# Gate weights as three bf16 planes, the first expert block turned in halves, expert products ordered high parts first

### Which function is being tuned?

```python
logits = x @ w_gate                       # 1536 rows, 8 experts
expert_idx = np.argmax(logits, axis=1)
logits_shift = logits - logits.max(-1, keepdims=True)
probs = np.exp(logits_shift)
probs /= probs.sum(-1, keepdims=True) + 1e-09
gate_w = probs[np.arange(N), expert_idx]
out = np.zeros((N, D), dtype=np.float32)
for e in range(E):
    mask = expert_idx == e
    xe = x[mask]
    h = np.maximum(xe @ w1[e], 0.0)       # 512 -> 1024
    ye = h @ w2[e]                        # 1024 -> 512
    out[mask] = gate_w[mask, None] * ye
```

### Which lines change?

- The gate weight is split into three bf16 parts, each multiplied into one of the three planes of am once the slot products have used them; twelve bf16 products of 60 columns replace twelve fp32 ones of 20, one reduction adds the three sums, and the fp32 copies of the planes go. These products move behind block 1's hidden products.
- The exponential moves ahead of block 0's relus on ScalarE, and the gate weight's sum and reciprocal ahead of the slot sums on VectorE; one of the three planes is made on ScalarE instead of VectorE.
- Block 0's hidden rows are turned and rounded in two halves; its high products of the first half come before the slot products. Its low part is made after gather_ix.
- In hidden and output products of every block the high-part products come first and the low-part ones last, and each waits only for its own part.

```diff
+            act.wait_ge(shifted_ok, 1)
+            act.activation(expl[:, :, :], shifted[:, :, :], ACT.Exp).then_inc(expl_ok, 1)
             relu(0, 0)
             relu(0, 1)
-            hidden_part(0)
-            act.wait_ge(shifted_ok, 1)
-            act.activation(expl[:, :, :], shifted[:, :, :], ACT.Exp).then_inc(expl_ok, 1)
-
-            act.wait_ge(onehots_ok, 1)
-            act.copy(bmf, bm[:, :, :].rearrange("p (a c) s -> p a c s", a=KD)).then_inc(bmf_ok, 1)
+            act.wait_ge(first_ht_ps, 1)
+            act.copy(hT_hi[:, 0:KD, :], ps[:, 5, :].rearrange("p (a s) -> p a s", s=P)).then_inc(first_hh_ok, 1)
+            act.wait_ge(am_ok, 1)
+            act.activation(am[:, :, 2, :], am[:, :, 0, :], ACT.Copy, scale=row_id[:, 0:1]).then_inc(am_rows_ok, 1)
+            act.wait_ge(ht_ps, 1)
+            act.copy(hT_hi[:, KD:, :], ps[:, 6, :].rearrange("p (a s) -> p a s", s=P)).then_inc(hh_ok, 1)
...
+            TB = [P, NT, MAXB]
+            dve.tensor_tensor(am[:, :, 0, :], bcast(iota20[:, :], 1, TB), bcast(blkf, 2, TB), ALU.is_equal).then_inc(am_ok, 1)
+            dve.wait_ge(am_ok, 1)
+            dve.tensor_tensor(am[:, :, 1, :], am[:, :, 0, :], bcast(where[:, 0, :], 2, TB), ALU.mult)
             dve.tensor_tensor(bm[:, :, :], bcast(iota128[:, :], 1, [P, NT, P]), bcast(within, 2, [P, NT, P]),
-                              ALU.is_equal)
-            TB = [P, NT, MAXB]
-            link(dve.tensor_tensor(am[:, :, 0, :], bcast(iota20[:, :], 1, TB), bcast(blkf, 2, TB), ALU.is_equal))
-            dve.tensor_tensor(am[:, :, 1, :], am[:, :, 0, :], bcast(where[:, 0, :], 2, TB), ALU.mult)
-            dve.tensor_tensor(am[:, :, 2, :], am[:, :, 0, :], bcast(where[:, 1, :], 2, TB), ALU.mult).then_inc(onehots_ok, 1)
-            hidden_part(0)
+                              ALU.is_equal).then_inc(onehots_ok, 1)
+            dve.wait_ge(expl_ok, 1)
+            link(dve.tensor_reduce(den, expl[:, :, :], AX, ALU.add))
+            link(dve.tensor_scalar(den, den, 1e-9, None, ALU.add))
+            link(dve.reciprocal(gatew, den))
...
             dve.tensor_copy(gather_ix[:, 1:MAXB], slotv[:, 1, 1:]).then_inc(ix_ok, 1)
+            hidden_part(0)
...
-            dve.wait_ge(expl_ok, 1)
-            link(dve.tensor_reduce(den, expl[:, :, :], AX, ALU.add))
-            link(dve.tensor_scalar(den, den, 1e-9, None, ALU.add))
-            link(dve.reciprocal(gatew, den))
-            dve.tensor_tensor(amg, am[:, :, 0, :], bcast(gatew, 2, TB), ALU.mult).then_inc(amg_ok, 1)
-
             x_part(1)
+            link(dve.tensor_copy(parts[:, 0, :], gatew))
+            link(dve.tensor_tensor(gatew, gatew, parts[:, 0, :], ALU.subtract))
+            link(dve.tensor_copy(parts[:, 1, :], gatew))
+            dve.tensor_tensor(am[:, :, 1, :], am[:, :, 0, :], bcast(parts[:, 1, :], 2, TB), ALU.mult)
+            link(dve.tensor_tensor(gatew, gatew, parts[:, 1, :], ALU.subtract))
+            link(dve.tensor_tensor(am[:, :, 2, :], am[:, :, 0, :], bcast(gatew, 2, TB), ALU.mult))
+            dve.tensor_tensor(am[:, :, 0, :], am[:, :, 0, :], bcast(parts[:, 0, :], 2, TB), ALU.mult).then_inc(amg_ok, 1)
+
             dve.wait_ge(gate_ps, 1)
-            link(dve.tensor_copy(gates[:, :], ps[:, 7, GATES:GATES + MAXB]))
+            link(dve.tensor_reduce(gates[:, :], ps[:, 7, GATES:GATES + 3 * MAXB].rearrange("p (a b) -> p b a", b=MAXB), AX,
+                                   ALU.add))
...
+            def hidden_half(b, n, slot):
                 at = slice(n * HALF, (n + 1) * HALF)
                 for a in range(KD):
-                    last = thrice(ps[:, 2 + n, :], (xs_hi[:, a, :], xs_lo[:, a, :]),
-                                  (w1s[:, slot, 0, a, at], w1s[:, slot, 1, a, at]), a == 0, a == KD - 1)
+                    for i in range(2):
+                        pe.matmul(ps[:, 2 + n, :], xs_hi[:, a, :], w1s[:, slot, i, a, at], start=a == 0 and i == 0, stop=False)
+                if n == 0:
+                    after(pe, xsl_ok, b + 1)
+                for a in range(KD):
+                    last = pe.matmul(ps[:, 2 + n, :], xs_lo[:, a, :], w1s[:, slot, 0, a, at], start=False, stop=a == KD - 1)
                 last.then_inc(he_ps, 1)
...
-                after(pe, xsl_ok, b + 1)
+                after(pe, xsh_ok, b + 1)
...
+            def out_high(slot, part):
+                for a in part:
+                    for i, w in enumerate((w2_hi, w2_lo)):
+                        pe.matmul(ps[:, 0, :], hT_hi[:, a, :], w[:, slot, a, :], start=a == 0 and i == 0, stop=False)
+
+            def out_low(b, slot):
+                after(pe, hl_ok, b + 1)
+                for a in range(KF):
+                    last = pe.matmul(ps[:, 0, :], hT_lo[:, a, :], w2_hi[:, slot, a, :], start=False, stop=a == KF - 1)
+                last.then_inc(y_ps, 1)
+
             def expert_out(b, j):
...
+                after(pe, w2l_ok, (j + 1) * KD)
+                after(pe, hh_ok, b + 1)
+                after(pe, y_ok, b)
+                slot = bass.ds(j & 1, 1)
+                out_high(slot, range(KF))
+                out_low(b, slot)

             pe.wait_ge(w1l_ok, KD)
-            hidden_half(0, 1)
+            hidden_half(0, 0, 1)
             pe.wait_ge(ohb_ok, 1)
             ranks(NT).then_inc(rank_ps, 1)
-            hidden_half(1, 1)
-            turn_h(0)
-
+            hidden_half(0, 1, 1)
+            pe.wait_ge(hs_ok, 1)
+            transposes(5, lambda a: hs[:, a * P:(a + 1) * P], KD).then_inc(first_ht_ps, 1)
+            pe.wait_ge(hs_ok, 2)
+            transposes(6, lambda a: hs[:, (KD + a) * P:(KD + a + 1) * P], KD).then_inc(ht_ps, 1)
+
+            pe.wait_ge(w2l_ok, KD)
+            pe.wait_ge(gtv_ok, 2)
+            pe.wait_ge(first_hh_ok, 1)
+            out_high(0, range(KD))
             pe.wait_ge(onehots_ok, 1)
+            pe.wait_ge(am_rows_ok, 1)
...
-            pe.wait_ge(w2l_ok, KD)
-            pe.wait_ge(hl_ok, 1)
-            pe.wait_ge(gtv_ok, 2)
-            expert_out(0, 0)
+            pe.wait_ge(hh_ok, 1)
+            out_high(0, range(KD, KF))
+            out_low(0, 0)
             turn_x(1)
-
-            pe.wait_ge(bmf_ok, 1)
-            pe.wait_ge(amg_ok, 1)
-            for i in range(NT):
-                last = pe.matmul(ps[:, 7, GATES:GATES + MAXB], bmf[:, i // (NT // KD), i % (NT // KD), :], amg[:, i, :],
-                                 start=i == 0, stop=i == NT - 1)
-            last.then_inc(gate_ps, 1)

             pe.wait_ge(meta_ok, 1)
             nb = pe.value_load(metai[0:1, 0:1], min_val=NT, max_val=MAXB - 1)
             before = pe.alloc_register("before")
             pe.reg_mov(before, expert_hidden(1))
+            pe.wait_ge(amg_ok, 1)
+            for i in range(NT):
+                last = pe.matmul(ps[:, 7, GATES:GATES + 3 * MAXB], bm[:, i, :],
+                                 am[:, i, :, :].rearrange("p a b -> p (a b)"), start=i == 0, stop=i == NT - 1)
+            last.then_inc(gate_ps, 1)
             turn_x(2)
             turn_h(1)
```

More of the change, by code:

```diff
@@ L102, in attention_gelu_ffn_routed_experts @@
         gates = sb("gates", [P, MAXB])
+        parts = sb("parts", [P, 2, NT], BF16)
+        row_id = sb("row_id", [P, 1])
         slotf = sb("slotf", [P, MAXB])
@@ L161, in attention_gelu_ffn_routed_experts @@
         raw2 = over_xlo[:, :, 0:2 * DM].rearrange("p a (b d) -> p a b d", d=DM)
-        bmf = over_xhi[:, :, FE:FE + (NT // KD) * P].rearrange("p a (c s) -> p a c s", s=P)
-        amg = over_xlo[:, 0:1, FE:FE + NT * MAXB].rearrange("p a (i b) -> p (a i) b", b=MAXB)
         le = over_xlo[:, 3:4, FE:FE + MAXB * E].rearrange("p a (b e) -> p (a b) e", e=E)
-        sel = over_xlo[:, 0:1, FE + NT * MAXB:FE + NT * MAXB + 2 * E * E].rearrange("p a (c b e) -> p (a c) b e", b=E, e=E)
+        sel = over_xlo[:, 0:1, FE:FE + 2 * E * E].rearrange("p a (c b e) -> p (a c) b e", b=E, e=E)
         hs = sbl("hs", [P, FE])
@@ L206, in attention_gelu_ffn_routed_experts @@
             "shifted_ok", "expl_ok", "ohb_ok", "rank_ps", "onehots_ok", "slot_ps", "meta_ok", "ix_ok", "rt"))
-        gtv_ok, first_ohb, first_rank, first_known, bm0_ok, slot0_ps, ix0_ok, bmf_ok, amg_ok, gate_ps = map(sem, (
-            "gtv_ok", "first_ohb", "first_rank", "first_known", "bm0_ok", "slot0_ps", "ix0_ok", "bmf_ok", "amg_ok",
+        gtv_ok, first_ohb, first_rank, first_known, bm0_ok, slot0_ps, ix0_ok, amg_ok, gate_ps = map(sem, (
+            "gtv_ok", "first_ohb", "first_rank", "first_known", "bm0_ok", "slot0_ps", "ix0_ok", "amg_ok",
             "gate_ps"))
         ktv_sb = sem("ktv_sb")
+        first_ht_ps, first_hh_ok, am_ok, am_rows_ok = map(sem, ("first_ht_ps", "first_hh_ok", "am_ok", "am_rows_ok"))
         raw1_in, raw2_in = ([sem(f"raw{i}_in{half}") for half in range(2)] for i in (1, 2))
@@ L447, in _ @@
                       allow_small_or_imprecise_dtypes=True)
+            pool.iota(row_id[:, :], [[0, 1]], base=0, channel_multiplier=1, allow_small_or_imprecise_dtypes=True)
```

(23 more changed lines are left out.)

### What did one profiled run look like?

The page is one execution under the profiler, slowest core; times in us unless marked ns, Lnnn a source line. Parts: engine busy times, 40 slices in busy tenths (PEclk is TensorE's granted clock), DMA queues, the critical chain, the costliest instruction groups (busy, mean ns, idle before and its releaser), DMA issues.

```text
span 596.1 us, 10102 instructions
## 1 busy us (share of the span) xinstructions
PE 551.1 (92%) x3244; PEld 441.4 (74%) x3245; DVE 322.8 (54%) x529; ACT 292.3 (49%) x482; POOL 127.7 (21%) x191
## 2 busy tenths in 40 slices
PE   4976798989998999999999999989999999999984
PEld 3354676778786778788888888867788888888763
DVE  6466865566665664664536667573727122147620
ACT  3486555666665664664444456433535122246420
POOL 4574212222222222210000010002413112123120
PEclk9998999999998997999999999999999999999997
DMA  9989543333434231232431940107915411116200
GB/s 234 222 191 211 142 120 84 85 85 88 116 98 153 82 89 35 76 101 77 143 100 53 354 158 1 70 15 274 362 56 193 165 35 53 35 40 269 85 20 22
DMA packets 88532, 71.41 MB, mean 120 GB/s; under 512 B 34415, under 2 KB 71279, under 8 KB 88496
## 3 DMA queue, kind: packets, MB, share of 16 engines
q1 hardware_dynamic: 85936, 63.34, 36.6%
q0 software_dynamic: 2560, 7.61, 3.6%
HBM read 64.63 MB, written 7.08 MB: 120 GB/s over the span
## 4 chain that ended last, share of the span: by engine, by line
PE 65%; issue 16%; DVE 8%; ACT 6%; POOL 3%; DMA 1%; DVEq 0%; ACTq 0%; POOLq 0%
PE ps L1180 54%; PE ps L1174 5%; PE ps L1357 2%; POOL sc L465 1%; PE ps L1204 1%; ACT ex L584 1%; PE ps L1248 1%; POOL pn L472 1%; PE ps L1228 1%; ACT ex L581 1%; DVE sm L849 1%; DVE w1s L1124 1%; DVE gf L909 1%; DMA kst<-in_k_dram 1%; DVE kT L798 1%
## 5 line engine op out<-in xcount | busy, mean ns | idle before, releaser
L1180 PE MATMUL ps<-xhi,wi_hi 128*128 128x512 f32 x192 | 78.3, 408 | 3.1 <-DVE xlo L825 3.1
L1180 PE MATMUL ps<-wo_hi,g_hi 128*128 128x512 f32 x192 | 78.4, 408 | 0.0
L1180 PE MATMUL ps<-xlo,wi_hi 128*128 128x512 f32 x192 | 76.8, 400 | 0.0
L1180 PE MATMUL ps<-xhi,wi_lo 128*128 128x512 f32 x192 | 76.7, 399 | 0.0
L1180 PE MATMUL ps<-w1s,xs_hi 128*128 (+1 forms) x240 | 75.6, 396 | 1.0 <-DVE xs_lo L1017 1.0
L1180 PE MATMUL ps<-wo_hi,g_lo 128*128 128x512 f32 x192 | 75.2, 392 | 0.0
L1180 PE MATMUL ps<-wo_lo,g_hi 128*128 128x512 f32 x192 | 74.8, 390 | 0.0
L869 DVE TENSOR_TENSOR wo_lo<-wo,wo_hi 128x512 fp32r<-128x512 f32 x48 | 39.8, 830 | 32.1 <-ACT wo_hi L603 31.4
L909 DVE TENSOR_TENSOR gf<-ps,sig 128x512 f32<-128x512 f32 x48 | 33.1, 691 | 42.0 <-ACT sig L642 41.9
L1180 PE MATMUL ps<-w_hi,hT_hi 128*128 (+1 forms) x120 | 49.5, 413 | 3.9 <-DVE hT_lo L1022 3.2
L911 DVE TENSOR_TENSOR g_lo<-gf,g_hi 128x512 fp32r<-128x512 f32 x48 | 33.2, 692 | 33.4 <-ACT g_hi L648 33.4
(11 more groups left out here) (198 smaller groups left out, 1000.0 us busy)
## 6 DMA issues: line engine op xcount, KB each, us to landing
wi<-in_moe_w_in_dram SPq DMA_DIRECT2D x48, 256.0 KB, 3.4
wo<-in_moe_w_out_dram SPq DMA_DIRECT2D x48, 256.0 KB, 2.7
over_xhi<-in_moe_w_dram SPq DMA_DIRECT2D x10, 1024.0 KB, 6.0
over_xlo<-in_moe_w_dram SPq DMA_DIRECT2D x20, 512.0 KB, 6.6
vwin<-in_v_dram SPq DMA_DIRECT2D x20, 192.0 KB, 3.4
kst<-in_k_dram SPq DMA_DIRECT2D x6, 512.0 KB, 5.6
qst<-in_q_dram SPq DMA_DIRECT2D x12, 256.0 KB, 5.4
vst<-in_v_dram SPq DMA_DIRECT2D x6, 512.0 KB, 6.8
```

Source lines behind the costliest of these rows:

```text
L1180: last = pe.matmul(dst, lhs[x], rhs[y], start=start and i == 0, stop=stop and i == 2)
```

### How fast was the old version?

| | before |
|---|---|
| time, median of 3 (lowest to highest) | 598.68 us (598.48 to 599.0) |
| the profiled execution: its time, its span | 597.97 us, 596.1 us |
| mean granted TensorE clock, as a share of full speed | 0.982 |
| PE busy | 551.1 us (92%) |
| DVE busy | 322.8 us (54%) |
| ACT busy | 292.3 us (49%) |
| POOL busy | 127.7 us (21%) |
| chain that ended last | PE 65%, issue 16%, DVE 8%, ACT 6%, POOL 3%, DMA 1% |

### What happened to the run time?

Faster: a run takes 0.54% less time than it did.

| | before | after |
|---|---|---|
| median of 19 runs each, alternating | 599.33 us (597.13 to 603.03) | 596.48 us (593.59 to 599.84) |
| ratio, with its 95% interval | | 0.9946 (0.9928 to 0.9964) |
| the profiled execution: time, span | 597.97 us, 596.1 us | 597.67 us, 595.9 us |
| mean granted TensorE clock | 0.982 | 0.970 |
| PE / DVE / ACT / POOL busy, us | 551.1 / 322.8 / 292.3 / 127.7 | 553.5 / 323.5 / 291.4 / 130.8 |

What follows compares the result with a forecast made beforehand. TensorE was taken as the bound behind the feed-forward stage; 1.4 (tail) + 0.5 (late xs_lo wait) + 0.3 to 0.7 (block 1's hT_lo) + 0.6 (start) gave about 2.9 us, so 595.8 us, range 594.2 to 597.3.

Steps and rivals of the forecast that it cites:

- The end: Last block's expert products: high ones start on the high part alone and cover the low part's subtraction, gaining 1.4 us.
- The late wait for xs_lo: One of two 0.5 us waits for xs_lo goes, since it is wanted only after eight products.
- The start: Block 2 starts only about 0.6 us earlier, first xs_lo wait included, because TensorE waits for its gather.
- another 0.3 to 0.7 at block 1's output products: Block 1's 0.7 us wait for hT_lo goes, clipped by the next gather to 0.3 to 0.7 us.
- metai, the plan of blocks and experts, would come about 1 us later: Routing: hT_lo's subtraction now stands behind the slot products, so metai comes about 1 us later than 403.5.
- the saved 2.3 us of gate products would mostly not arrive: Gate products fall from 2.83 us to about half a microsecond, but later metai and block 2's gather withhold most.
- when TensorE would be ready for block 2's rows: Block 2's start: TensorE would be ready near 411.4 us, ahead of the gathered rows.
- the gather that was forecast to hold it up: Block 2's gather, issued some 0.7 us later, lands near 413.0 us and makes TensorE wait.
- The other side: Later metai delays next weights' splitting ahead of blocks 1 and 2's VectorE work, cancelling the tail: 598.8 us; slower 0.03.

### Why was the prediction right in sum and wrong in its parts?

The forecast was 595.8 us, 2.9 us faster; measured are 0.9946 of before, 3.2 us of 598.68. The main cause of the gain is the order of the expert products: with high parts first and low parts last, and nothing else of the change, the kernel took 0.9938 of before (0.9908 to 0.9968). By trace most of it, 2.7 us, lies in the last block, where 24 products wait for the hidden rows with nothing else to do.

- *The end, forecast at 1.4 us: the right place, half the size.* The forecast took the 1.24 us in which VectorE makes the low part and 0.23 us of issue behind it; the 1.24 went, the 0.23 us stand ahead of the high products as well. The step that failed is that this was the whole price of the wait. TensorE's 2.54 us of idleness also brought its clock down: the granted clock was 0.50 for the next 3.1 us (1.2 instead of 2.4 GHz) and the 24 products took 7.38 us; with 1.28 us of idleness it stayed at 1.00 and they took 5.89. With useless products in the old wait, and the wait itself left as it was, they took 5.89 us too, and the kernel 0.9971 of before. So the end gave 1.24 + 1.49 = 2.7 us. Putting the old order back in the last block of the changed kernel alone cost 2.7 us there by trace, 0.33% (2.0 us) by time. That the clock falls when TensorE has little to do and rises with activity is what the Trainium skill says in "TensorE: Matmul & The Clock Gate", section "What's actually happening"; the traces agree, with granted clocks of 0.50 and 1.00.
- *The late wait for xs_lo, forecast at 0.5 us:* it went. The stretch from block 1's output products to the last block's is 1.99 us shorter, and 1.24 of that is the wait above. Of the 0.75 left, about 0.5 is the late wait; the rest is that block 1's output products, with no wait ahead of them, take 5.62 us instead of 5.88.
- *The start, forecast as a gain of 0.6 us with another 0.3 to 0.7 at block 1's output products: no gain seen.* From the end of the feed-forward layer to block 1's output products the profile of the changed kernel took 40.35 us, that of the kernel before 40.09; the same code scattered by 0.8 to 1.6 us there, so this difference says nothing. The forecast that metai, the plan of blocks and experts, would come about 1 us later was right: 0.91. That the saved 2.3 us of gate products would mostly not arrive was right as well. The step that failed was when TensorE would be ready for block 2's rows. The forecast said 411.4 us; it was 416.95, which is 413.9 with the later end of the feed-forward layer (3.0 us) taken off. Two things were left out. First, block 1's products cannot start until 2.0 us after metai is written, for reads into registers among other things; the old gate products covered that delay, and the changed kernel's TensorE stood still until 409.44 us. The 2.0 us were the same in all four profiles where the products hung on metai, also in the one where useless products kept TensorE at work meanwhile. Second, after those waits the clock fell (0.58), and from the first of the 24 hidden products to the gate products it took 7.16 us instead of the 5.55 of a run at full clock. So TensorE came later than the gather that was forecast to hold it up, which itself landed about when forecast: at 415.7, or 412.7 on the same count, against 413.0. That gather is next in line: with the gap filled by useless products the clock held, and TensorE waited 2.73 us for block 2's rows, which were slow in that execution; with metai made earlier, the clock held too, and the rows landed at 411.45 us and were turned at 411.60 without a wait. Besides, in three of the five profiles with the rebuilt start the clock had fallen at block 0 as well (0.54, 1.6 us), in none of the three with the old one; that is too few to tell whether the rebuilding brings it about.
- *The other side, metai pushing out the splits of the next weights, for 598.8 us:* it didn't come about in the changed kernel, but the routing work can cost that much. Without the new order, everything else of the change made the kernel 2.5 us slower (1.0041, interval 1.0012 to 1.0070). In the first stage, 4.05 us longer than before in that profile, TensorE waits 1.0 us for block 2's rows and 1.7 us for block 2's xs_lo, which comes late because the gate products do; block 1's hidden products take 1.6 us more at the fallen clock, and so do block 0's. The new order hides the wait for xs_lo. Which of the parts of the rebuilt start (the bf16 gate weights, the halves of block 0, the moved exponential) costs what was not taken apart.

So two errors met, and that the sum came out is luck: the end was worth 1.3 us more than forecast, the start and block 1 about 1.3 us less (0.6 and 0.4 forecast, -0.26 in the two profiles, with the scatter named above). The remedy for the start shows in the run that made metai 1.20 us earlier, by putting the first block's low part into VectorE's wait for the slot products: its stretch up to block 1's output products is 2.3 us shorter than the changed kernel's. In time that run took 0.9931 of before, which its interval (0.9904 to 0.9958) doesn't separate from 0.9946. Whether it is faster stays open.

### What carries over to other kernels?

Before products are taken off the busiest engine, look at what they cover: where the next work hangs on a value still being computed, and on reading it into registers, the time saved becomes a wait. Price a wait of TensorE by the products behind it as well, from a stretch of the same trace where the clock has fallen. When a product is taken in parts, put the part whose operand comes last at the end and wait for it there; within the loop here that cost nothing (24 output products took 5.62 us in either order), and it paid most where the loop ends.

### What did the runs show of the hardware?

- Waits of about 2.5 us at the loop's end, behind the eight turns of the last hidden rows, brought the granted clock to 0.50 and 0.58 in the stretches behind them, and the 24 products to 7.38 and 7.43 us; waits of about 1.3 us in the same place left it at 1.00. Ten bf16 products whose result nobody reads, in a 2.5 us wait, kept it there.
- At block 1, two waits of 1.3 to 1.4 and 2.2 to 2.4 us with four turns between them were followed by a granted clock of 0.58 to 0.61 in three profiles; waits of 1.87 and 1.32 us in the same places left it at 1.00 in another.
- Reading metai into registers took TensorE's queue 0.50 us for the first value and 0.30 us for the next, and the first dependent product started 2.0 us after metai was written, in four profiles.
- Block 1's gather of 256 KB landed 3.3 to 3.8 us after its issue with no weight loads beside it, block 2's 6.3 to 9.1 us after it beside 4 MB of weights. The spread was between executions, and its cause was not tried.
